# The output product of a two-layer chain as seven half-size products in a stage of its own, and another order of small items

**Profiler page.** One profiled execution on the slowest core, in us unless ns is written; L12 is line 12 of the kernel. 1 busy time (PEld: TensorE's weight loads), 2 busy tenths in 40 slices (PEclk: granted clock), 3 DMA queues, 4 the chain that ended last, 5 costly groups with the idle time before them and its releaser, 6 DMA issues.

```text
span 1295.2 us, 21979 instructions
## 1 busy us (share of the span) xinstructions
PE 1282.9 (99%) x8582; PEld 1075.6 (83%) x8582; DVE 917.4 (71%) x1172; ACT 514.8 (40%) x892; POOL 312.1 (24%) x323
## 2 busy tenths in 40 slices
PE   9989999999999999999999999999999999999998
PEld 7768878888788899888888899888888888888886
DVE  5758877778777537968778755866866786677666
ACT  5456766767666555444444512201200120122000
POOL 0226676576764540000000210100100200020000
PEclk9989999999999999999999999999999999999999
DMA  9799878787766599352535499544355445545201
GB/s 352 255 320 333 266 251 272 249 266 243 250 189 211 181 338 392 117 199 103 196 123 218 136 348 360 195 163 130 114 179 171 144 155 166 178 146 193 84 1 66
DMA packets 154711, 267.29 MB, mean 206 GB/s; under 512 B 11376, under 2 KB 74352, under 8 KB 152304
## 3 DMA queue, kind: packets, MB, share of 16 engines
q1 hardware_dynamic: 154608, 265.88, 59.9%
HBM read 186.12 MB, written 79.71 MB: 205 GB/s over the span
## 4 chain that ended last, share of the span: by engine, by line
PE 98%; DVE 1%; issue 1%; ACT 1%; POOL 0%; POOLq 0%; ACTq 0%
PE psum L996 9%; PE psum L1103 9%; PE psum L1104 9%; PE psum L1105 9%; PE psum L997 8%; PE psum L998 8%; PE psum L1044 7%; PE psum L1045 7%; PE psum L1046 7%; PE psum L1140 4%; PE psum L1141 4%; PE psum L1142 4%; PE psum L943 4%; PE psum L963 1%; PE psum L968 1%; PE psum L973 1%
## 5 line engine op out<-in xcount | busy, mean ns | idle before, releaser
L996 PE MATMUL psum<-a_hi,m_hi 128*128 128x288 f32 x768 | 236.4, 308 | 0.0
L997 PE MATMUL psum<-a_lo,m_hi 128*128 128x288 f32 x768 | 227.5, 296 | 0.0
L998 PE MATMUL psum<-a_hi,m_lo 128*128 128x288 f32 x768 | 226.7, 295 | 0.0
L831 POOL TENSOR_TENSOR h_out<-g_s,v_s 128x288 f32<-128x288 f32 x192 | 167.8, 883 | 158.0 <-ACT v_s L1404 100.9
L996 PEld LDWEIGHTS psum<-a_hi,m_hi 128*128 128x128 f32 x768 | 144.8, 189 | 47.3 <-issue 26.0
L1044 PE MATMUL psum<-ring_hi,ow_hi 128*128 128x512 f32 (+1 forms) x420 | 154.6, 368 | 0.0
L1045 PE MATMUL psum<-ring_lo,ow_hi 128*128 128x512 f32 (+1 forms) x420 | 154.5, 368 | 0.0
L1046 PE MATMUL psum<-ring_hi,ow_lo 128*128 128x512 f32 (+1 forms) x420 | 154.5, 368 | 0.0
L1729 DVE SCALAR_TENSOR_TENSOR g_s<-g_s,psum 128x288 f32<-128x288 f32 x192 | 85.8, 447 | 94.4 <-ACT g_s L1402 93.4
L1631 DVE TENSOR_TENSOR ring_lo<-quarter,ring_hi 128x1024 fp32r<-128x1024 f32 (+1 forms) x99 | 111.8, 1134 | 51.0 <-ACT ring_hi L1314 50.7
L1314 ACT CAST ring_hi<-quarter 128x1024 fp32r<-128x1024 f32 (+1 forms) x99 | 95.3, 963 | 127.3 <-PE psum L1046 126.5
(11 more groups left out here) (206 smaller groups left out, 2636.9 us busy)
## 6 DMA issues: line engine op xcount, KB each, us to landing
h_scratch<-h_out SPq DMA_DIRECT2D x96, 288.0 KB, 4.8
quarter<-h_scratch SPq DMA_DIRECT2D x14, 1536.0 KB, 7.1
wa_hi<-w_scratch SPq DMA_DIRECT2D x70, 256.0 KB, 4.9
wa_lo<-w_scratch SPq DMA_DIRECT2D x70, 256.0 KB, 5.5
wb_hi<-w_scratch SPq DMA_DIRECT2D x70, 256.0 KB, 2.8
wb_lo<-w_scratch SPq DMA_DIRECT2D x70, 256.0 KB, 3.5
kT<-in_kT SPq DMA_DIRECT2D x8, 1152.0 KB, 8.5
v_sb<-in_v SPq DMA_DIRECT2D x8, 1152.0 KB, 7.4
```

What stands on the lines that cost most here:

```text
L831: nc.gpsimd.tensor_tensor(h_out[k % H_BUFS][:, t, :], g_s[n % G_BUFS][:], v_s[n % G_BUFS][:], ALU.mult).then_inc(h_ready, 1)
L996: nc.tensor.matmul(in_ps(n, which), hi, a2_hi[:, t, par, :], start=par == 0, stop=False)
L997: nc.tensor.matmul(in_ps(n, which), hi, a2_lo[:, t, par, :], start=False, stop=False)
L998: last = nc.tensor.matmul(in_ps(n, which), lo, a2_hi[:, t, par, :], start=False, stop=par == 1)
```

**Old kernel.**

- median of 3 runs: 1296.04 us (1295.32 to 1299.02)
- profiled execution: 1297.18 us, its span 1295.2 us
- TensorE (PE) busy: 1282.9 us, 99% of the span
- weight loads (PEld): 1075.6 us, 83%
- VectorE (DVE) / ScalarE (ACT) / GpSimd (POOL) busy: 917.4 / 514.8 / 312.1 us
- DMA: 267.29 MB, mean 206 GB/s
- chain that ended last: PE 98%
- PE waits, 0 to 100 us: busy 48.47 of 50 us, then 45.35 of 50 us (granted clock 0.93 there)
- one VectorE operation, 128 x 1024 float32: 1.22 us
- weights of a group of products: 7 x 2 transfers of 256 KB

**Reference program.**

```python
def sm_attn(qq, kk, vv):                        # q, k, v: (8, 8, 576, 64), p: (8, 8, 32, 64)
    s = scale * np.matmul(qq, kk.transpose(0, 1, 3, 2))
    ...
    return np.matmul(a, vv)
p_packed = sm_attn(p, k, v)
out = sm_attn(q, p_packed, p_packed)            # then x: (4608, 512)
...
def _moe_ref(x, w_gate, w_val, w_out, rms_g):   # d_ff 1536
    ...
    return (silu * val @ w_out).astype(np.float32)
def _moe2_ref(x, w1, w2, w3, w_out):            # d_ff 1024, w3 (1024, 1024), w_out (1024, 512)
    a = x @ w1
    b = x @ w2
    h = a * b @ w3
    return (h @ w_out).astype(np.float32)
```

**Modification.** The output product leaves the third stage. Each group's h (`h_`, 256 rows of it) goes to DRAM (`store_h2`), and a fourth stage, `outof(1, t, pos)`, computes out = h wf over the same tiles as the second stage with seven products. Here the tokens are stationary: each 128 tokens of a half tile meet 256 columns of weights. The seven sums of quarters of wf are made by jobs in the first stage as for the other weights (4 jobs in place of 3, a job every 8 slots in place of 9) and loaded at the end of the third stage and the start of the fourth. The wide products rotate through four pairs of PSUM banks in place of three. The table of slots and the order of kinds of small items are new.

```diff
+KD = FC2 // 2
+STEPS = (KH // 2, KD // 2)
...
-WHEN = {("S1", 0): -46, ("S1", 1): -44, ("AT", 0): -41, ("AT", 1): -41, ("PV", 0): -39, ("PT", 0): -38, ("S2", 0): -35,
-        ("G", 0): -34, ("S2", 1): -23, ("Z", 0): -19, ("Z", 1): -14, ("SS", 0): -12, ("M", 0): -9, ("M", 1): -6,
-        ("M", 2): -5, ("M", 3): -3, ("M", 4): -1, ("M", 5): 4, ("shift1", 0): -44, ("exp1", 0): -42, ("exp1", 1): -42,
-        ("sums1", 0): -41, ("shift2", 0): -34, ("exp2", 0): -31, ("sums2", 0): -31, ("norm2", 0): -25, ("inner", 0): -32,
-        ("shift2", 1): -22, ("exp2", 1): -20, ("sums2", 1): -17, ("norm2", 1): -16, ("a2_split", 0): -3,
-        ("a2_split", 1): 2, ("gain", 0): -15, ("parities", 0): -15, ("parities", 1): -13, ("inverse", 0): -12,
-        ("scale", 0): -6}
-
-WHEN_SECOND = {("AT", 0): 0, ("AT", 1): 0, ("sums1", 0): 0, ("PV", 0): 0, ("PT", 0): 0, ("S2", 0): 2, ("shift2", 0): 3,
-               ("G", 0): 0, ("exp2", 0): 5, ("sums2", 0): 5, ("inner", 0): 6, ("norm2", 0): 7, ("S2", 1): 7, ("Z", 0): 12,
-               ("shift2", 1): 8, ("exp2", 1): 10, ("sums2", 1): 10, ("norm2", 1): 11, ("Z", 1): 13, ("SS", 0): 15,
-               ("gain", 0): 5, ("parities", 0): 12, ("parities", 1): 14, ("inverse", 0): 15, ("scale", 0): 20}
-WHEN_FIRST = {("M", 2): 0, ("M", 3): 0, ("M", 4): 2, ("M", 5): 4}
-KINDS = ("AT", "PV", "PT", "S1", "S2", "G", "Z", "SS", "M")
+WHEN = {("S1", 0): -47, ("S1", 1): -45, ("AT", 0): -41, ("AT", 1): -39, ("PV", 0): -37, ("PT", 0): -35, ("S2", 0): -34,
+        ("G", 0): -34, ("S2", 1): -20, ("Z", 0): -18, ("Z", 1): -13, ("SS", 0): -9, ("M", 0): -6, ("M", 1): -4,
+        ("M", 2): -4, ("M", 3): -1, ("M", 4): -1, ("M", 5): 2, ("shift1", 0): -45, ("exp1", 0): -43, ("exp1", 1): -40,
+        ("sums1", 0): -38, ("shift2", 0): -32, ("exp2", 0): -28, ("sums2", 0): -28, ("norm2", 0): -25, ("inner", 0): -33,
+        ("shift2", 1): -19, ("exp2", 1): -17, ("sums2", 1): -17, ("norm2", 1): -16, ("a2_split", 0): -2,
+        ("a2_split", 1): 5, ("gain", 0): -18, ("parities", 0): -14, ("parities", 1): -10, ("inverse", 0): -9,
+        ("scale", 0): -3}
+
+WHEN_SECOND = {("AT", 0): 0, ("AT", 1): 0, ("sums1", 0): 1, ("PV", 0): 1, ("PT", 0): 3, ("S2", 0): 3, ("shift2", 0): 4,
+               ("G", 0): 5, ("exp2", 0): 6, ("sums2", 0): 7, ("inner", 0): 5, ("norm2", 0): 7, ("S2", 1): 7, ("Z", 0): 10,
+               ("shift2", 1): 9, ("exp2", 1): 11, ("sums2", 1): 11, ("norm2", 1): 11, ("Z", 1): 14, ("SS", 0): 15,
+               ("gain", 0): 7, ("parities", 0): 13, ("parities", 1): 14, ("inverse", 0): 15, ("scale", 0): 21}
+WHEN_FIRST = {("M", 2): 1, ("M", 3): 2, ("M", 4): 5, ("M", 5): 6}
+
+KINDS = ("AT", "PT", "Z", "SS", "PV", "G", "S1", "S2", "M")
 FIRST_ITEMS = [("S1", 0, 0), ("S1", 0, 1), ("AT", 0, 0), ("AT", 0, 1), ("PV", 0, 0), ("PT", 0, 0), ("G", 0, 0), ("S2", 0, 0),
                ("S2", 0, 1), ("Z", 0, 0), ("Z", 0, 1), ("SS", 0, 0), ("M", 0, 0), ("S1", 1, 0), ("M", 0, 1), ("S1", 1, 1)]
...
-JOBS_WO, JOBS_W12, JOBS_WF = KH, 2 * PAIRS, 3
+JOBS_WO, JOBS_W12, JOBS_WF = KH, 2 * PAIRS, KD
 JOBS = JOBS_WO + JOBS_W12 + JOBS_WF
-JOB_FIRST, JOB_SLOTS = 8, 9
+JOB_FIRST, JOB_SLOTS = 8, 8
 JOB_SUM, JOB_CAST, JOB_SUB, JOB_STORE = 6, (8, 9), (9, 10), 11
 JOB_PARTS = (slice(0, 4), slice(4, 7))
...
+def step_at(d, t, pos, j):
+
+    return Q * STEPS[0] * TILES1 * d + STEPS[d] * (Q * t + pos) + j
+
+
+def t_sums(d, t, i, j):
+
+    n = STEPS[d]
+    return 4 * STEPS[0] * TILES1 * d + 4 * n * t + {P7: j + 1, P6: n + j + 1, P5: 2 * n + 2 * j + 1, P4: 2 * n + 2 * j + 2}[i]
...
         def in2_ps(g, i):
             if g >= PAIRS:
-                bank = (2, 4, 0)[(Q * (g - PAIRS) + i) % 3]
+                bank = (0, 4, 6, 2)[(Q * (g - PAIRS) + i) % 4]
                 return psum[:, bank:bank + 2, :]
             return psum[:, 2 + (Q * g + i) % 4, :].rearrange("p (a n) -> p a n", a=2)
...
-        def chain(t, name):
+        def result(d, t, part):
+
+            if d == 0:
+                return part[:, :, 0:width1(t)]
+            return part.rearrange("p a (b n) -> p (a b) n", n=2 * P)[:, 0:width1(t) // P, :]
+
+        def chain(d, t, name):
             bank = chain_bank(t, name)
-            return psum[:, bank:bank + 2, 0:width1(t)]
+            return result(d, t, psum[:, bank:bank + 2, :])
 
         def width1(t):
             return BANK if t else TH
...
+            def load_vw(i):
+                for n, part in enumerate((vw_hi[i], vw_lo[i])):
+                    sp.dma_start(part[:].rearrange("p c m -> p (c m)").bitcast(F32), wfs_dram[n, i]).then_inc(ow_loaded[i], 16)
+
+            def load_quarter(d, t, n):
                 h, k = ((0, 0), (1, 0), (0, 1), (1, 1))[n]
-                if t:
-                    sp.wait_ge(quarter_loaded[n], 16 * t)
-                sp.dma_start(quarter_of(t, n)[:, :, 0:width1(t)], h_quarters[k][:, :, tokens1(t, h)]).then_inc(quarter_loaded[n], 16)
+                if tiles(d, t):
+                    sp.wait_ge(quarter_loaded[n], 16 * tiles(d, t))
+                sp.dma_start(quarter_of(d, t, n)[:, :, 0:width1(t)], (h_quarters, h2_quarters)[d][k][:, :, tokens1(t, h)]
+                             ).then_inc(quarter_loaded[n], 16)
...
+            def store_h2(g):
+                t, p = divmod(g, PAIRS)
+                sp.wait_ge(h22_ready, g + 1)
+                sp.wait_ge(h12_ready, g + 1)
+                sp.dma_start(h2_dram[2 * p:2 * p + 2, :, tile2_tokens(t)].rearrange("c p n -> p c n"), (wide if t else small)["h"][g % 2][:]
+                             ).then_inc(h2_stored[g % 2], 16)
+
+            def store_out(t, k, h, part, stored):
+                sp.dma_start(out[tokens1(t, h), 2 * P * k:2 * P * (k + 1)].rearrange("(m p) n -> p m n", p=P), result(1, t, part[:])
+                             ).then_inc(stored, 16)
 
...
-                                         bd[:, 4 * h:4 * h + 4, :]).then_inc(out_stored, 16)
+                    if i == P6 and g:
+                        store_h2(g - 1)
+                if t == WIDE and p == 0:
+                    for n in (0, 3, 1):
+                        load_quarter(1, 0, n)
+                    load_vw(P1)
+                if t == WIDE and p == 1:
+                    sp.wait_ge(x_lo_ready, Q * TILES1)
+                    load_quarter(1, 0, 2)
+                if g == GROUPS - 2:
+                    sp.wait_ge(prod_done[P3], g + 1)
+                    for i in (P7, P6, P4):
+                        load_vw(i)
                 if p == 1 and 0 < t < WIDE:
                     sp.wait_ge(x_lo_ready, Q * (t + 1))
                     for k, h, part in ((1, 1, x22), (0, 1, x12), (1, 0, x21)):
                         load_x(t + 1, k, h, part[:])
 
-            for m in range(BLOCKS2):
-                sp.wait_ge(bd_ready, BLOCKS2 * (PAIRS * WIDE - 1) + m + 1)
-                h, row = divmod(m, 4)
-                sp.dma_start(out_tiles[half_tile(WIDE, h)][P * row:P * (row + 1), :], bd[:, m, :]).then_inc(out_stored, 16)
-            sp.wait_ge(out_stored, 16 * (1 + 2 * (WIDE - 1) + BLOCKS2))
+            sp.wait_ge(prod_done[P3], GROUPS)
+            for i in (P5, P2, P3):
+                load_vw(i)
+            load_quarter(1, 1, 3)
+            store_h2(GROUPS - 1)
+            for t in range(TILES1):
+                more = t + 1 < TILES1
+                if more:
+                    h2_in_dram(sp, t + 1)
+                if more and t:
+                    sp.wait_ge(t_lo_ready, step_at(1, t, 0, 0))
+                    load_quarter(1, t + 1, 3)
+                if more:
+                    sp.wait_ge(t_lo_ready, step_at(1, t, 4, 0))
+                    load_quarter(1, t + 1, 0)
+                    sp.wait_ge(t_lo_ready, step_at(1, t, 5, 0))
+                    load_quarter(1, t + 1, 1)
+                sp.wait_ge(y21_ready, tiles(1, t) + 1)
+                store_out(t, 1, 0, o21, y21_stored)
+                if more:
+                    sp.wait_ge(t_lo_ready, step_at(1, t, 6, 0))
+                    load_quarter(1, t + 1, 2)
+                sp.wait_ge(y22_ready, tiles(1, t) + 1)
+                store_out(t, 1, 1, o22, y22_stored)
+                sp.wait_ge(y11_ready, tiles(1, t) + 1)
+                store_out(t, 0, 0, o11, y11_stored)
+                taken(sp, 1, t, P3)
+                store_out(t, 0, 1, o12, y12_stored)
+            for stored in (y11_stored, y12_stored, y21_stored, y22_stored):
+                sp.wait_ge(stored, 16 * 2 * TILES1)
 
...
+            def outof(d, t, pos):
...
                 if i == P1:
                     if t:
-                        pe.wait_ge(y11_ready, t)
+                        pe.wait_ge(y11_ready, n)
+                    elif d:
+                        pe.wait_ge(c21_ready, GROUPS)
                     else:
...
-                    taken(pe, t, P5)
-                first = i in (P1, P7, P4, P2)
-                for j in range(STEPS):
-                    k = STEPS * (Q * t + pos) + j
-                    hh, hl = ring_hi[k % RING], ring_lo[k % RING]
```

(177 more changed lines are left out.)

415 lines of the change are left out of this document (168 added, 247 removed).

**After the run.** The edit cost 0.88% of the run time.

| | before | after |
|---|---|---|
| median | 1296.57 us (1295.32 to 1299.02, 4 runs) | 1308.03 us (1304.7 to 1313.5, 4 runs) |
| span of the profiled execution | 1295.2 us | 1302.9 us |
| PE / DVE / POOL busy | 1282.9 / 917.4 / 312.1 us | 1270.0 / 951.1 / 342.1 us |
| PE idle in the span | 12.3 us | 32.9 us |
| DMA | 267.29 MB | 310.62 MB |

The changed kernel is slower: ratio to before 1.0088, interval 1.0066 to 1.011. The profiled execution is the fastest of the four, so its trace accounts for 7.7 us of a median difference of 11.5 us (7.7 is the difference of the two spans).

The account below looks back on a forecast made before the run. TensorE, busy 99% of the span, was taken as the bound; -14.5 + 2 (narrow groups) + 1.5 (new stage) + 0.5 (end) - 1 (item order) = -11.5 us, giving 1284.5 us, between 1279 and 1292.

Parts of the forecast that it names:

- weights in the narrow groups: Narrow groups, third stage: 3.7 MB of weights wanted every 10.1 us with DMA engines full; 0 to 5 us waits, 2 likeliest.
- TensorE saves 14.5 us: Output product: 864 matmuls of 512 columns, 195.9 us, become 1512 of 256 columns, 181.4 us.
- The new stage's vector work: Fourth stage: 26 operations of 1.22 us per wide tile, 32 us, hide under 40 us of matmuls.
- The new stage's start costs 1.5 us: Start of the fourth stage: 3 MB of weights load only after the last product, beside a 20 us narrow tile.
- The new order of small items wins 1 us: New order of small items: can win little, 1 us, as TensorE hardly waits between 100 and 500 us.
- The end costs 0.5 us more: End of the kernel: stays a copy and a store, 0.5 us more.
- lose the output matmuls between them: Groups of products: without output matmuls between them, narrow groups want weights every 10.1 us; priced as 2 us of waits.
- The strongest way to the other side: Weights and h traffic starve narrow groups 12 us, each new-stage tile boundary costs 2 us: 1303 us; slower given 0.04.

**Why the prediction of 1284.5 us was wrong.**

The forecast was 11.5 us less than before, within 1279 to 1292 us, with 0.89 for faster and 0.04 for slower. The kernel takes 1308.03 us, ratio 1.0088 (1.0066 to 1.011).

**The main cause** of the slower result is work of VectorE at the boundaries between wide tiles of the third stage, which the output matmuls had hidden: 9.1 us of idle TensorE in three boundaries, and 1.7 us more by one fall of its clock. Before, 48 output matmuls of 0.227 us, 10.9 us, lay between the third and the fourth product of a group, and in the last group of a tile VectorE made the rests (the parts that rounding left over) of the next tile's operands meanwhile, at times when GpSimd did nothing. With those matmuls gone the fourth product is done 2.7 us after the third, but VectorE still makes the rests ahead of its sum. It waits for the operand (1.7 us at two boundaries, 3.6 at the third), and then two operations of 1.22 us take 3.46 and 3.41 us because GpSimd sums in SBUF at the same time. That makes VectorE late for what remains of the group and for the next operand, on which TensorE waits. Moving the rests behind the sums of the fourth and fifth product brought the kernel to 1297.09 us, 11 us less; leaving VectorE's order and making GpSimd wait brought it to 1296.91 us, with the early order and the early wait still there. Either removes the loss, so it takes both the early order and the two engines side by side in SBUF.

**The second cause** is the one the forecast named and priced too low: weights in the narrow groups. It was put at 2 us, 0 to 5; TensorE lost 6.5 us there, and the granted clock was 0.77 and 0.81 in two stretches of 4 us (768 to 776 us), which is another 0.42 x 4 = 1.7 us. With an eighth of the bytes for four groups the kernel took 1299.5 us, 8.5 us less. Not all of the 6.5 us is bandwidth: 1.8 us of waiting for weights stayed with the bytes gone, behind a pause of 11 us in which SyncE issues no load until the y tiles are stored. With the rests moved and the bytes taken away together it took 1289.8 us, ratio 0.9943 (0.9928 to 0.9958), inside the range that was forecast. That kernel leaves out most of the weights of four groups, so it shows the size of the loss and is no way around it; of the kernels that load all their weights the best took 1296.91 us, ratio 0.9999 (0.999 to 1.0009), no faster than before.

Point by point:

- *TensorE saves 14.5 us, because 256-column matmuls come every 0.12 us, more than half of the wide ones.* Right: 181.8 us in place of 195.9, 14.1 us saved.
- *The new stage's vector work, 32 us under 40 us of matmuls, hides.* Right within the stage: TensorE is busy for all of 1140 to 1260 us, over the boundaries of its tiles too.
- *The new stage's start costs 1.5 us, for weights loaded late.* The size was near (2.4 us), the mechanism was not: TensorE waited for VectorE's rest of the second product, whose cast waits until VectorE has finished the last group, not for weights.
- *The new order of small items wins 1 us.* Not shown. The first two stages end 1.6 us earlier in the profiled execution, but the traces of four other kernels with the same two stages lie from 1.7 us earlier to 1.0 us later than the one of before. The term also hid two large ones: the new order in the old kernel costs 6 us (1303.56 us), the old order in the changed kernel 5 to 6 us (1314.02 us), so the order belongs to the tighter spacing of the jobs.
- *The end costs 0.5 us more.* From the last matmul's start to the end of the span it is 4.7 us before and 4.8 after.
- *The failed step* is the sentence that the product groups "lose the output matmuls between them", which was followed for the DMA engines alone. The forecast checked VectorE's total in the new stage and never its order in the wide groups, whose cover it had just taken away. That step stands in the sum at nothing, and it measured 10.8 us (9.1 us of waits at three boundaries, 1.7 us of clock). The second miss is one of size: 2 us for the narrow groups, where 6.5 us and 1.7 us of clock were lost. The groups there want 3.7 MB of weights and 0.5 MB of stored h every 10.1 us, by the forecast's own interval, which is about 415 GB/s where the DMA engines moved 385 at a share of 1.04, so the rows at hand already pointed beyond 2 us. The strongest way to the other side was put at 1303 us and had the starved narrow groups in it, but looked for VectorE's lateness at the boundaries of the new stage, where there is none. A chance of 0.04 for slower was too small for a change that takes 10.9 us of cover from each of 15 wide groups.

Median against trace: the profiled execution is 7.7 us longer than that of before, the medians differ by 11.5 us. What the other three executions lost beyond it is open. The spread of the first two stages may be a part: in the traces of the four edited kernels that share them the third stage starts at 746.6 to 749.3 us, in the profiled execution here at 746.77 us.

**What to carry to other kernels.**

When matmuls are taken out of the middle of a group, list what the other engines did under them and look at when each of those operations now runs, and beside which GpSimd operation; a total of busy time that still fits says nothing on when an engine that runs its instructions in order gets to each of them. Price a faster stretch by the transfers it wants per microsecond, and where the DMA share already reads 1.0 take the loss as the likely case. A table of slots is tuned to one spacing of jobs: it is right or wrong with it, so judge the two together.

**What the runs showed of the hardware.**

- A VectorE operation with both inputs in SBUF, 128 x 1024 float32, takes 1.22 us alone and 3.41 to 3.46 us beside a GpSimd operation on SBUF; one with an input in PSUM keeps its 1.22 us (863.49 us, beside the GpSimd sum at 863.86 us). The two slowed ones end 1.1 us after the GpSimd operation beside them (868.75 and 872.08 us), as if each had started its work only then. GpSimd is held up in turn: its sum at 868.97 us, begun while the first rest ran, takes 3.11 us in place of 2.40. The Trainium skill, "SBUF — State Buffer", section "SBUF: two separate sides", says that the port pair VectorE and GpSimd share is an exclusive lock held for a whole instruction, also for a VectorE operation with two SBUF inputs against a GpSimd operation that reads SBUF; the trace agrees, with 3.46 us for 1.22 us of work.
- Matmuls of 256, 288 and 512 columns of these rounded float32 operands start every 0.120, 0.133 and 0.227 us. Over the columns at 2.4 GHz (0.107, 0.120, 0.213) that is 13 ns each time, which is why halving the columns of a matmul costs 6% more for the same work. The Trainium skill, "TensorE: Matmul & The Clock Gate", section "Wait — 56ns, not 53.3ns?", gives about 2.5 ns for it, for back-to-back matmuls of 128 and 512 columns at the full clock; here, where each matmul brings its own weights, the measured 13 ns decide.
- TensorE's granted clock fell from 1.00 beside waits of 2 to 3 us: 0.77 in 768 to 772 us and 0.81 in 772 to 776 us, around and behind the wait of 2.9 us for weights that ended at 769.95 us, and 0.57 in 1036 to 1040 us, behind one of 2.1 us that ended at 1034.95 us. Each is a mean over two levels: from 769.95 to 773.54 us matmuls of 256 columns start every 0.21 to 0.22 us, the 1.2 GHz level, and behind that every 0.12 us again. With an eighth of the weights' bytes a wait of 1.8 us at the first of these places left it at 1.00; with the rests moved as well the wait there was 2.4 us and the clock fell again (0.88 and 0.70 in 768 to 776 us).
